# Gated linear attention with two feed-forward layers: four levels of a duo in two TensorE steps, and a buffer of its own for the rank's sum

**Profile.** The page is one execution under the profiler, slowest core; times in us unless marked ns, Lnnn a source line. Parts: engine busy times, 40 slices in busy tenths (PEclk is TensorE's granted clock), DMA queues, the critical chain, the costliest instruction groups (busy, mean ns, idle before and its releaser), DMA issues.

```text
span 684.4 us, 20334 instructions
## 1 busy us (share of the span) xinstructions
PE 657.4 (96%) x8860; PEld 623.9 (91%) x8860; DVE 454.6 (66%) x809; ACT 284.9 (42%) x580; POOL 314.2 (46%) x262
## 2 busy tenths in 40 slices
PE   3898999999999999999999999999999999999998
PEld 2787789899999899999999899999999899999997
DVE  6988687876877765767777876666786641212654
ACT  2145624442567522223467532122367541112674
POOL 6563874883842452652663353461763220030522
PEclk9999999999999999999999999999999999999999
DMA  8422553522101211202101120301101010000010
GB/s 193 120 77 58 149 140 86 146 60 72 29 2 59 72 39 26 71 6 70 29 2 59 48 63 2 94 6 25 29 2 36 2 36 0 1 1 1 0 36 35
DMA packets 28170, 33.94 MB, mean 50 GB/s; under 512 B 9040, under 2 KB 21072, under 8 KB 28080
## 3 DMA queue, kind: packets, MB, share of 16 engines
q1 hardware_dynamic: 26864, 30.66, 16.8%
q10 hardware_dynamic: 1216, 1.97, 1.1%
HBM read 27.31 MB, written 4.72 MB: 47 GB/s over the span
## 4 chain that ended last, share of the span: by engine, by line
PE 81%; DVE 8%; POOL 3%; issue 3%; ACT 2%; DMA 1%; SPq 0%; DVEq 0%; ACTq 0%; POOLq 0%
PE acc L913 8%; PE acc L914 7%; PE acc L918 7%; PE hb L894 7%; PE hb L895 7%; PE hb L896 7%; PE att L762 5%; PE hb L933 4%; PE hb L935 4%; PE hb L934 4%; PE acc L953 4%; PE acc L954 4%; PE acc L961 4%; PE att L811 2%; DMA k_t<-in_kT_dram 1%
## 5 line engine op out<-in xcount | busy, mean ns | idle before, releaser
L1106 ACT ACTIVATE r_hi<-hb 128x386 fp32r<-128x386 f32 (+1 forms) x96 | 47.3, 492 | 226.3 <-PE hb L896 226.3
L1493 DVE SCALAR_TENSOR_TENSOR r_lo<-hb,r_hi 128x386 fp32r<-128x386 f32 (+1 forms) x96 | 52.5, 550 | 115.8 <-ACT r_hi L1106 115.6
L1651 POOL TENSOR_TENSOR r_lo<-conv,r_hi 128x384 fp32r<-128x384 f32 x64 | 65.3, 1020 | 132.9 <-ACT r_hi L1121 132.9
L1599 POOL TENSOR_TENSOR k_t<-k_t,blocks 112x512 f32<-112x512 f32 x60 | 81.1, 1353 | 63.4 <-PE att L762 54.3
L913 PE MATMUL acc<-r_hi,w_ch_hi 128*128 128x386 f32 (+1 forms) x288 | 101.8, 353 | 1.5 <-DVE x L1501 1.5
L1518 DVE SCALAR_TENSOR_TENSOR conv<-hb,convw,conv 128x384 f32<-128x384 f32 x128 | 78.9, 616 | 34.9 <-ACT conv L1138 32.2
L894 PE MATMUL hb<-u_hi,w_ch_hi 128*128 128x386 f32 (+1 forms) x288 | 97.7, 339 | 0.0
L895 PE MATMUL hb<-u_hi,w_ch_lo 128*128 128x386 f32 (+1 forms) x288 | 97.4, 338 | 0.0
L914 PE MATMUL acc<-r_hi,w_ch_lo 128*128 128x386 f32 (+1 forms) x288 | 97.3, 338 | 0.0
L896 PE MATMUL hb<-u_lo,w_ch_hi 128*128 128x386 f32 (+1 forms) x288 | 96.9, 336 | 0.0
L953 PE MATMUL acc<-w_out_hi,r_hi 128*128 128x384 f32 x191 | 66.5, 348 | 0.0
(11 more groups left out here) (184 smaller groups left out, 1332.5 us busy)
## 6 DMA issues: line engine op xcount, KB each, us to landing
v_p<-in_vn_dram SPq DMA_DIRECT2D x12, 384.0 KB, 3.8
out_dram<-ostage SPq DMA_DIRECT2D x23, 192.0 KB, 2.0
gates<-in_fT_dram SPq DMA_DIRECT2D x20, 192.0 KB, 3.5
q_t<-in_qT_dram SPq DMA_DIRECT2D x20, 192.0 KB, 3.7
k_t<-in_kT_dram SPq DMA_DIRECT2D x20, 192.0 KB, 3.5
ostage<-in_w_ch_dram SPq DMA_DIRECT2D x14, 192.0 KB, 3.4
conv<-in_w_ch_dram SPq DMA_DIRECT2D x10, 192.0 KB, 3.5
ostage<-in_w_out_dram SPq DMA_DIRECT2D x5, 192.0 KB, 2.9
```

What stands on the lines that cost most here:

```text
L1599: nc.gpsimd.tensor_tensor(view, view, gated_by, ALU.mult).then_inc(k_ready, 1)
```

**Old kernel.**

- median of 3 runs: 685.88 us (684.62 to 686.31)
- the profiled execution's own time: 686.16 us
- its span in the profile: 684.4 us
- TensorE matmul (PE), busy: 657.4 us, 96%
- TensorE weight load (PEld), busy: 623.9 us, 91%
- VectorE (DVE), busy: 454.6 us, 66%
- ScalarE (ACT), busy: 284.9 us, 42%
- GpSimd (POOL), busy: 314.2 us, 46%
- chain that ended last: PE, DVE, POOL, issue, ACT: 81%, 8%, 3%, 3%, 2%

**Computes.**

```python
# attention: q, k, v, f_logit of (4, 8, 768, 48)
f = sigmoid(f_logit)
for t in range(768):
    state = f[:, :, t, :, None] * state + einsum('bhd,bhe->bhde', k[:, :, t], v[:, :, t])
    y[:, :, t] = einsum('bhd,bhde->bhe', q[:, :, t], state)
x = y, heads side by side                      # (4, 768, 384)
# mix over tokens (rank 32), then a feed-forward layer of 1536
u = x + (x.transpose(0, 2, 1) @ U @ V).transpose(0, 2, 1)
x = u + relu(u @ w_ch1) @ w_ch2
# a feed-forward layer of 1024 with a gate from a convolution of 3 taps over tokens
h = relu(x @ w_in)
out = (h * sigmoid(conv3(h, conv_w))) @ w_out
```

**Change tried.** For the nine later duos the matmuls of levels 4 and 8 are issued in one step of TensorE (that of `st` 3), and those of 16 and 32 in another (`st` 5). So that both levels' operands exist at once, the even level keeps its queries and keys, and those of the odd level are written to other buffers: `gates[0]` for the queries, the first part of `near_p` and back to `k_t` for the keys. VectorE and GpSimd write the half that they scale straight to the other buffer, and ScalarE copies the half that isn't scaled (`copy_beside`). The two levels' scores stand side by side in PSUM, 32 columns each; ScalarE takes the last level's without waiting for level 16's, which VectorE takes behind it. The next duo's gates are loaded after the last level, since their buffer is now in use until then. The rank's sum moves from the buffer of the convolution to `near_p`, with other waits, and its split has one copy on ScalarE and two instructions on VectorE.

```diff
+PAIR_ENDS = (LEVELS - 3, LEVELS - 1)
 def on_pe(n, st):
-    return n < DUOS or st >= 2
+    return n < DUOS or st in PAIR_ENDS
...
-        rank_sum = conv[0:RANK, 0, :]
+        rank_sum = near_p[0:RANK, WIDE // 2:WIDE // 2 + DM]
...
+        def q_at(n, st):
+            return gates[0] if near(n) and st in (LEVELS - 3, LEVELS - 2) else q_t[q_of(n)]
+        def k_at(n, st):
+            return near_p if near(n) and st in (LEVELS - 3, LEVELS - 2) else k_t[set_of(n)]
...
             def load_f(n):
...
+                elif n > DUOS:
+                    sp.wait_ge(level_done, levels(n - 1, LEVELS - 1))
...
-                        elif st == 1:
+                        elif st == LEVELS - 1:
                             load_f(n)
...
# TensorE
-                if st < LEVELS:
+                if near(n) and st < LEVELS:
+                    if st == PAIR_ENDS[0]:
+                        pe.wait_ge(x_copied, copies(set_before(n)))
+                    else:
+                        pe.wait_ge(level_taken, taken(n, PAIR_ENDS[0]))
+                    for level in (st - 1, st):
+                        c, half = 1 << level, 32 * (level - st + 1)
+                        pe.wait_ge(k_ready, gated(n, level - 1))
+                        pe.wait_ge(q_ready, scaled(n, level - 1))
+                        if level == st:
+                            pe.wait_ge(q_beside, besides(n, st))
+                            pe.wait_ge(k_beside, besides(n, st))
+                        for u in range(2):
+                            for r in range(PAIRS):
+                                for par, ch in QUADRANTS:
+                                    rows, o, first, g = slice(C * par, C * par + D), C * ch, at(u, r, ch), u * PAIRS + r
+                                    moving = split_blocks(q_at(n, level)[rows, first:first + C], c)[:, :, 1, :]
+                                    mm = pe.matmul(banks[o:o + C - c, par, g * C + half:g * C + half + 32],
+                                                   k_at(n, level)[rows, first:first + C - c],
+                                                   moving, start=True, stop=True, skip_group_check=True)
+                    mm.then_inc(level_done, 1)
+                elif st < LEVELS:
...
# ScalarE
+            def copy_beside(n, st):
+                c = 1 << st
+                act.wait_ge(q_ready, scaled(n, st - 1))
+                act.wait_ge(k_ready, gated(n, st - 1))
+                nc.scalar.copy(split_blocks(q_at(n, st + 1)[0:PR, :], c)[:, :, 0, :],
+                               split_blocks(q_at(n, st)[0:PR, :], c)[:, :, 0, :]).then_inc(q_beside, 1)
+                if st == 2:
+                    act.wait_ge(near_summed, near_step(n, NEAR_STEPS - 1))
+                nc.scalar.copy(split_blocks(k_at(n, st + 1)[0:PR, :], c)[:, :, 1, :],
+                               split_blocks(k_at(n, st)[0:PR, :], c)[:, :, 1, :]).then_inc(k_beside, 1)
...
-                if st == LEVELS - 2 and not by_vector(n, st):
+                if near(n) and st in (2, LEVELS - 2):
+                    copy_beside(n, st)
...
+                    first = C // 2 if near(n) else 0
...
-                            banks.rearrange("p b (g x) -> p (b g) x", x=C)[rows, :, 0:C // 2]).then_inc(last_taken, 1)
+                            banks.rearrange("p b (g x) -> p (b g) x", x=C)[rows, :, first:first + C // 2]).then_inc(last_taken, 1)
...
-                for i in (2, 0):
-                    nc.scalar.copy(rstack[RANK * i:RANK * (i + 1), :], rank_sum).then_inc(rank_hi_ready, 1)
+                nc.scalar.copy(rstack[0:RANK, :], rank_sum).then_inc(rank_hi_ready, 1)
...
-                if q == 0 and b > 0:
-                    act.wait_ge(rank_hi_ready, 2 * (b + 1))
-                    act.wait_ge(rank_ready, b + 1)
...
# VectorE
+            def paired_levels(n, st):
+                c = 1 << st
+                if st in PAIR_ENDS:
+                    dve.wait_ge(level_done, levels(n, st))
+                dve.wait_ge(q_ready, scaled(n, st - 1))
+                products_made(dve, n, st)
+                old, new = q_at(n, st)[0:PR, :], q_at(n, st if st in PAIR_ENDS else st + 1)[0:PR, :]
+                nc.vector.tensor_tensor(split_blocks(new, c)[:, :, 1, :], split_blocks(old, c)[:, :, 1, :],
+                                        block_product(products(gates[0], blocks[0], st), c, 0), ALU.mult).then_inc(q_ready, 1)
+                if st == PAIR_ENDS[0]:
+                    take_scores(n, st - 1).then_inc(level_taken, 1)
+                    merge_products(n, st)
+                    dve.wait_ge(level_taken, taken(n, st - 1))
+                    take_scores(n, st, C // 2).then_inc(level_taken, 1)
+                    return
+                merge_products(n, st)
+                if st == PAIR_ENDS[1]:
+                    dve.wait_ge(last_taken, 2 * last_levels(n))
+                    take_scores(n, st - 1).then_inc(level_taken, 1)
...
# the rank's sum on VectorE
+                if b + 1 < B:
+                    dve.wait_ge(near_summed, near_step(DUOS * (b + 1), 0))
+                else:
+                    dve.wait_ge(near_summed, near_step(NDUO - 1, NEAR_STEPS - 1))
                 sums = [ring_bank(ring_use(b, "rank", 0), DM)[RANK * i:RANK * (i + 1), :] for i in range(3)]
-                dve.wait_ge(g_lo_ready, 2 * N2 * b - 1)
                 nc.vector.tensor_copy(rank_sum, sums[0]).then_inc(rank_summed, 1)
...
-                nc.vector.tensor_copy(rstack[RANK:2 * RANK, :], rank_sum).then_inc(rank_mid_ready, 1)
-                dve.wait_ge(rank_hi_ready, 2 * b + 1)
-                lo = slice(2 * RANK, 3 * RANK)
-                nc.vector.tensor_tensor(rstack[lo, :], rank_sum, rstack[lo, :], ALU.subtract).then_inc(rank_ready, 1)
+                high = rstack[RANK:2 * RANK, :]
+                nc.vector.tensor_copy(high, rank_sum).then_inc(rank_mid_ready, 1)
+                dve.wait_ge(rank_mid_ready, b)
+                nc.vector.tensor_tensor(rstack[2 * RANK:3 * RANK, :], rank_sum, high, ALU.subtract).then_inc(rank_ready, 1)
...
# GpSimd
+                    elif st == 2:
+                        pool.wait_ge(near_summed, near_step(n, NEAR_STEPS - 1))
...
-                    nc.gpsimd.tensor_tensor(view, view, gated_by, ALU.mult).then_inc(k_ready, 1)
+                    made = view if new is old else split_blocks(new, c)[:, :, 0, :]
+                    nc.gpsimd.tensor_tensor(made, view, gated_by, ALU.mult).then_inc(k_ready, 1)
```

More of the change, by code:

```diff
@@ L206 @@
 SCALED_AT = numbered(lambda t: t[0] == "att" and t[2] < LEVELS)
-TAKEN_AT = numbered(lambda t: t[0] == "att" and t[2] >= 0 and by_vector(t[1], t[2]) and on_pe(t[1], t[2]))
+TAKEN_AT = numbered(lambda t: t[0] == "att" and (t[2] in (2, *PAIR_ENDS) if t[1] >= DUOS else t[2] >= 0 and by_vector(t[1], t[2])))
 QUARTER_AT = numbered(lambda t: t[0] == "att" and t[2] == LEVELS - 2 and not by_vector(t[1], t[2]))
@@ L230, in near_duos, with besides @@
     return n - DUOS + 1
+def besides(n, st):
+    return 2 * (n - DUOS) + st // 2
 def selves(n):
@@ L458, in bass_gla_lowrank_mix_ffn_gated_conv_ffn @@
         near_half = sem("near_half")
+        q_beside, k_beside = sem("q_beside"), sem("k_beside")
         near_moved, near_added, near_taken = sem("near_moved"), sem("near_added"), sem("near_taken")
@@ L503, in near_moves, with rank_halves @@
             return 16 * 4 * near_duos(n)
+        def q_at(n, st):
+            return gates[0] if near(n) and st in (LEVELS - 3, LEVELS - 2) else q_t[q_of(n)]
+        def k_at(n, st):
+            return near_p if near(n) and st in (LEVELS - 3, LEVELS - 2) else k_t[set_of(n)]
         def fours(ap):
             return ap.rearrange("p (n four) -> p four n", four=4)
+        def rank_halves(b):
+            return b + 2
         def self_products(n):
@@ L736, in attention @@
                     own_sums(range(2))
-                if st < LEVELS:
+                if near(n) and st < LEVELS:
[20 more added lines that the diff above has]
+                elif st < LEVELS:
                     c = 1 << st
-                    if near(n) and st == 2:
-                        pe.wait_ge(x_copied, copies(set_before(n)))
                     if (n, st) != (0, 0):
@@ L744, in attention @@
                         pe.wait_ge(q_ready, scaled(n, st - 1))
-                        if not on_pe(n, st - 1):
-                            pass
-                        elif by_vector(n, st - 1):
+                        if by_vector(n, st - 1):
                             pe.wait_ge(level_taken, taken(n, st - 1))
@@ L769, in attention @@
                     pe.wait_ge(last_taken, 2 * last_levels(n))
+                    if near(n):
+                        pe.wait_ge(level_taken, taken(n, LEVELS - 1))
                     for u in range(2):
@@ L874, in mix_task @@
                     pe.wait_ge(rank_ready, b + 1)
-                    pe.wait_ge(rank_hi_ready, 2 * (b + 1))
+                    pe.wait_ge(rank_hi_ready, rank_halves(b))
```

(62 more changed lines are left out.)

**Outcome.** Run time went down by 0.56%.

| | before | after |
|---|---|---|
| median, 7 runs each | 686.31 us (684.62 to 688.63) | 682.39 us (680.67 to 688.0) |
| ratio of the runs | | 0.9944, 95% interval 0.9922 to 0.9966 |
| the profiled execution: its time, its span | 686.16, 684.4 us | 680.67, 679.1 us |

A forecast was written before the change was run, and what follows sets the result against it. TensorE was taken to set the end, busy 106.67 of 107 us where attention and feed-forward interleave. The terms 4.2 + 0.8 + 0.5 - 0.6 = 4.9 us gave 681.0 us, between 677.5 and 685.2.

The forecast's parts named there:

- The price of a block: TensorE's small-tile attention blocks: entering and leaving one costs 0.236 us beyond its matmuls; 18 fewer save 4.2 us.
- VectorE's waits: TensorE's two waits for scores, 1.3 us, placed in the first later duo between levels 4, 8 and 16; 0.8 taken back.
- The rank's own buffer: Rank's sum no longer queues behind conv and ScalarE's second copy goes; of TensorE's 0.6 and 0.2 us waits, 0.5 gained.
- ScalarE's 36 copies: Added ScalarE work, 20.7 us at 0.574 each, waiting in order ahead of ReLUs; charged 0.6 us.
- The way to the other side: Convolution's stretch: copies hold back ReLU, convolution and gate; a third of 20.7 us reaching TensorE gives 687.9 us; slower: 0.11.

**Why the prediction was right.**

It named 681.0 us, 4.9 below the 685.88 known then; measured were 682.39, 3.8 below 686.31. **The main cause of the gain is that TensorE enters and leaves its blocks of small attention tiles 18 times fewer.** With the merged levels put apart again, and every buffer, copy and wait of the change left in place, the kernel took 687.54 us, 1.0005 of the kernel before: 4.2 us were back, the whole gain within the intervals.

- **The price of a block.** The prediction read it off one block of the old trace, as what a block takes beyond its 64 loads: 0.236 us, and 18 blocks fewer made 4.2 us. In seven duos of the two traces 14 merged pairs gave 0.233 us each (0.28 for levels 4 and 8, 0.19 for 16 and 32), and taken apart again 0.26 each. That is again 4.2 us for 18, if the four pairs in the early stretch, where traces differ by more, gave as much. The gap of 0.25 us in the weight loads at a block's entry now stands once for a pair. Reading the price as the time between two large loads around the block, less the work, was the step that carried.

- **What the price is.** It shows at the entry. The blocks in tiles of up to 64 rows and 64 columns have a gap in the weight loads behind a float32r matmul, at the levels, the state's update and the output alike (0.24 to 0.26 us). The transposes of the same duo, behind waits too but on the whole array, have none. In the kernel after (start, duration of weight loads):

```profile
260.05 0.19 PEld L938 LDWEIGHTS hb<-u_lo,w_ch_hi 128*128 128x128 f32 x1
260.23 0.89 PEld L814 LDWEIGHTS att<-ident_r,k_t 112*128 112x128 f32 x8
```

  L814 follows the float32r matmul's load by 0.18 us, the ordinary spacing. A wait on a semaphore by itself is thus not the cause, and the second level of a merged pair, behind waits as well, starts within 0.08 us in the traced pairs but one (the first, which really waits). This points to the change from the whole array to a small tile, but doesn't show it. Each transpose leaves one record where each of the levels' float32 matmuls leaves two, so the transposes don't rule out that the gap comes with the change to such float32 matmuls; no run put one of these on the whole array right behind a float32r matmul. One small float32 matmul on the whole array between two merged levels cost 0.47 us, one in a tile 0.16, which fits a price for the tile. But the tile block behind that whole-array matmul started 0.04 us after its last load ended, in all nine places, with no gap of 0.25. The Trainium skill, "TensorEngine Tiling (Array Packing)", section Key Properties, says that changing the tiling mode, not just the tile, drains TensorE. The gaps behind the float32r matmuls agree with it, and that section has no figure. How much of the 0.47 us is drain wasn't separated.

- **VectorE's waits**, of which 0.8 us were taken back. The prediction put both waits for scores into the first later duo. One is there, before level 8, but the longer one is in the second, before level 16. From the old trace:

```profile
93.14 1.03 PE L762 MATMUL att<-q_t,k_t 48*56 48x32 f32 x64 [0.54 <-DVE scores L1223]
143.73 0.92 PE L762 MATMUL att<-q_t,k_t 48*48 48x32 f32 x64 [0.77 <-DVE scores L1223]
```

  These 1.3 us, and 0.2 us for queries in the first later duo, are gone; one wait of 1.0 us has come inside the first later duo's merged block, where VectorE was still splitting weights. That is some 0.5 us by the list of waits, in a stretch where traces differ by more, and no run tested it. It is a minor term, and it was put too high.

- **The rank's own buffer**, 0.5 us. With the sum put back in the convolution's buffer the changed kernel lost 0.58 and 0.56 us at two boundaries between batches, some 1.1 us in all by the trace; the time (683.84 us, 0.9951) can't tell it. The term was too low, since it counted only waits of the old kernel. The likely reason, not tested by itself, is that TensorE, once it runs ahead at the levels, meets the elementwise chain of the gate at a boundary, and that the rank's queue costs more there than before.

- **ScalarE's 36 copies**, charged with 0.6 us. Replaced by copies of one element, they gave back 1.3 us in the trace at the same boundaries (0.83 were left near its end), and no time that could be measured (0.9943 against 0.9944). The charge was too low, if the trace is taken at its word. Against the rank's 1.1 us they leave the boundaries about where they were: between the old and the new trace 0.10 and 0 us there.

- **The way to the other side** that was feared, copies that hold back the gate's chain in the convolution's stretch, is a real mechanism, but a near miss. With the copies made twice the kernel took 689.61 us (1.0032), with waits for the gate and for scores, and all of its cost after 152 us lay in those stretches or at their ends. Made once, they fit almost wholly into ScalarE's idle time, as the 1.3 us above shows beside 22.3 us of copies (36 at 0.62).

The terms as read one by one are 4.2 + 0.5 + 1.1 - 1.3 = 4.5 us, the timed difference 3.8 (2.3 to 5.4). The main term came out as forecast; that the total came so near owes something to luck, since the errors of the small terms (0.3 us less, 0.6 more, 0.7 less) partly cancel. The 5.3 us between the two profiled spans overstate it: 0.79 us was there before the first changed instruction.

**What to carry to other kernels.**

Where TensorE is full, look at what its stream pays between kinds of work: take the spacing of large loads on both sides of a small-tile block, subtract the block's loads and the ordinary spacing of the large ones, and multiply by the number of blocks that merging removes. Pay for the merging with engines that have idle time, but check their slack in the tightest stretch and not over the span: here copies of 0.62 us, even made twice, cost nothing in the first layer, while in the stretches of the convolution the doubled ones cost 1.3 to 1.9 us each. A freed engine may run into the next chain, so a second small change (here a buffer of its own at the boundary, worth 1.1 us by the trace) may be worth more beside the first than alone; what it is worth alone was not run.

**What the runs showed of the hardware that was not expected.**

Going from a float32r matmul on the whole array to float32 matmuls in tiles of up to 64 by 64 left a gap of 0.24 to 0.26 us in the weight loads, while transposes on the whole array entered from float32r matmuls with none, and a tile block behind one small float32 matmul on the whole array with 0.04 us. A single float32 matmul was recorded as two loads and two matmuls, and cost 0.16 us alone in one tile, where blocks that use all four tiles passed 64 such loads in 0.65 to 0.97 us. A ScalarE copy of a single element took 0.17 to 0.19 us, one of 112x512 elements 0.62.
